# A third bank for up products, and another order of the attention steps between them

### What is the reference?

```python
for t in range(S):                        # q, k, v, alpha: (4, 8, 768, 48)
    state = alpha[:, :, t, :, None] * state + einsum('bhd,bhe->bhde', k[:, :, t], v[:, :, t])
    y[:, :, t] = einsum('bhd,bhde->bhe', q[:, :, t], state)
x = y.transpose(0, 2, 1, 3).reshape(3072, 384)
h = x @ w_in                              # (384, 2048)
g = where(h >= 1, h, where(h <= -1, 0, (h + 1) ** 2 / 4))
x = g @ w_out                             # (2048, 384)
h = x @ moe2_w_in
y = (h * clip(h + 3, 0, 6) / 6) @ moe2_w_out
```

### What was edited?

The three PSUM banks of the attention become two, and the up products get the third (`HBANKS`). Where each bank serves is redrawn: in the first unit the accumulators' banks, not yet in use, hold pairs 1 and 3 and the additions. In the other units the additions use the bank that later takes the pair's keys and scores.

The order of a pair's pieces changes. Additions and states are made a step ahead, before the pair's rows are turned; the outputs from states go among the near scores of the same pair, no longer of the next; the outputs within chunks and the next pair's additions, the pair's third step, stand behind the down product. The first unit has an order of its own (`opening`). The rows of the unit after next are spread over other slots, the copies out of the accumulators (`finish`) go from VectorE to ScalarE, and the loads are reordered to suit.

```diff
+HBANKS = 3
-    first = 0 if u != -1 else 1
-    return {first: (0, 1), 2: (2,), 3 if u != -1 else 4: (3,), 5: (4, 5, 6, 7), 6: (8,), 8: (9,), 9: (10, 11)}
+    return {1: (0, 1), 2: (2,), 4: (3,), 5: (4, 5), 6: (6, 7), 7: (8,), 8: (9, 10), 10: (11,)}
+def place(s):
+    return divmod(s - 1, 3) if 0 < s < 13 else (0, -1)

-        h_ps = ctx.enter_context(nc.psum_tensor("h_ps", [P, 2, 512], F32))
+        h_ps = ctx.enter_context(nc.psum_tensor("h_ps", [P, HBANKS, 512], F32))
-        at_ps = ctx.enter_context(nc.psum_tensor("at_ps", [P, 3, 512], F32))
-        q_ps, k_ps, y_ps = at_ps[:, 0, :], at_ps[:, 1, :], at_ps[:, 2, :]
-        add_ps, score_ps = q_ps, k_ps
+        at_ps = ctx.enter_context(nc.psum_tensor("at_ps", [P, 2, 512], F32))
+        def first_bank(n):
+            return acc_ps[:, 0, :] if n in (1, 3) else at_ps[:, 0, :]
+        def second_bank(n):
+            return acc_ps[:, 1, :] if n in (1, 3) else at_ps[:, 1, :]
+        def add_bank(n):
+            return acc_ps[:, 2, :] if n < PAIRS else at_ps[:, 1, :]
...
             def to_dims(n):
                 pe.wait_ge(s_tm, 64 * (n + 1))
-                if n:
-                    pe.wait_ge(s_st, CHUNKS * n)
-                    pe.wait_ge(s_keep, 2 * n)
-                for t, dst in ((0, q_ps), (1, k_ps)):
+                if n >= PAIRS:
+                    pe.wait_ge(s_y, 2 * n)
+                    pe.wait_ge(s_st, CHUNKS * (n + 1))
+                elif n >= 2:
+                    pe.wait_ge(s_y, 2 * (n - 1))
+                    pe.wait_ge(s_keep, 2 * (n - 1))
+                if n % PAIRS == 0:
+                    pe.wait_ge(s_DT, n // PAIRS + 1)
+                for t, dst in ((0, first_bank(n)), (1, second_bank(n))):
...
             def additions(n):
-                pe.wait_ge(s_qT, n + 1)
-                pe.wait_ge(s_q24, n + 1)
+                if n >= PAIRS:
+                    pe.wait_ge(s_keep, 2 * n)
+                elif n:
+                    pe.wait_ge(s_st, CHUNKS * n)
...
-            def products(n, k):
-                additions(n)
-                pe.wait_ge(s_kT, n + 1)
-                pe.wait_ge(s_kd, n + 1)
-                if k:
-                    inter_ready(n - 1)
-                for c in range(CHUNKS):
-                    near_scores(n, c)
-                    if k:
-                        inter(n - 1, c)
-                for c in range(CHUNKS):
-                    last = far_scores(n, c)
-                last.then_inc(s_score, 1)
-                if k:
-                    intra(n - 1)
+            def products(n):
+                pe.wait_ge(s_kd, n + 1)
+                pe.wait_ge(s_kT, n + 1)
+                pe.wait_ge(s_qT, n + 1)
+                pe.wait_ge(s_q24, n + 1)
+                for c in range(CHUNKS):
+                    far_scores(n, c)
+                pe.wait_ge(s_st, CHUNKS * (n + 1))
+                pe.wait_ge(s_q48, n + 1)
+                for c in range(CHUNKS):
+                    inter(n, c)
+                    last = near_scores(n, c)
+                last.then_inc(s_score, 1)
+            def opening(s):
+                k, part = place(s)
+                if s == 0:
+                    to_dims(0)
+                    additions(0)
+                if part == 1:
+                    products(k)
+                if part == 2:
+                    if k + 1 < PAIRS:
+                        to_dims(k + 1)
+                        additions(k + 1)
+                    intra(k)
+            def between_pairs(a, s):
+                k, part = place(s)
+                if unit_ok(a) and part == 2:
+                    intra(PAIRS * a + k)
+                    if k + 1 < PAIRS:
+                        additions(PAIRS * a + k + 1)
             def attention(u, s):
...
+                if a == 0:
+                    opening(s)
+                elif unit_ok(a):
+                    if s == 0:
+                        additions(n)
+                    if part == 0:
+                        to_dims(n)
+                    if part == 1:
+                        products(n)
...
-                if s >= 2:
-                    pe.wait_ge(s_glo, s - 1)
+                if s >= HBANKS:
+                    pe.wait_ge(s_glo, s - HBANKS + 1)
...
                 attention(u, s)
                 if u >= 0:
                     down(u * FS + s)
+                    between_pairs(u + 1, s)
...
             # VectorE
             def attention(u, s):
...
+                if a == 0:
+                    if s == 0:
+                        levels(0)
+                        states(0)
+                    if part == 1:
+                        keep(k)
+                    if part == 2 and k + 1 < PAIRS:
+                        levels(k + 1)
+                        states(k + 1)
+                elif unit_ok(a):
+                    if s == 0:
+                        states(n)
+                    if part == 0:
+                        levels(n)
+                    if part == 1:
+                        keep(n)
+                    if part == 2 and k + 1 < PAIRS:
+                        states(n + 1)
...
-                if u >= 0 and s == FS - 1:
-                    finish(u)
```

More of the change, by code:

```diff
@@ L238, in write_k @@
                 sp.wait_ge(s_kh, 5 * (b + 1))
+                if b:
+                    sp.wait_ge(s_tm, 64 * PAIRS * b)
                 write_rows(bk, d_k, s_ko)
@@ L310, in unit @@
                 if unit_ok(a):
+                    load_kS(n + 1)
                     load_tm(n + 1)
-                    load_kS(n + 1)
-                    load_tm(n + 2)
                     load_kS(n + 2)
@@ L317, in unit @@
                     load_v(n + 2)
-                    load_tm(n + 3)
+                    load_tm(n + 2)
                     load_kS(n + 3)
@@ L321, in unit @@
                     load_v(n + 3)
+                    load_tm(n + 3)
                 if unit_ok(b):
                     n = PAIRS * b
-                    write_q(b)
                     write_k(b)
                     write_e(b)
-                    load_tm(n)
-                    load_kS(n)
-                    write_S(b)
+                    write_q(b)
                     if b:
                         load_v(n)
+                    load_kS(n)
+                    load_tm(n)
+                    write_S(b)
                     load_S(n)
@@ L395, in additions @@
                 pe.wait_ge(s_v[n % 2], 32 * (n // 2 + 1))
-                pe.wait_ge(s_qT, n + 1)
-                pe.wait_ge(s_q24, n + 1)
+                if n >= PAIRS:
+                    pe.wait_ge(s_keep, 2 * n)
+                elif n:
+                    pe.wait_ge(s_st, CHUNKS * n)
                 for c in range(CHUNKS - a % HALVES):
                     for (d0, d1), (t0, t1) in zip(DROWS, TROWS):
-                        last = nc.tensor.matmul(add_ps[d0:d1, c * D:(c + 1) * D], kS[t0:t1, c, :], vv[t0:t1, n % 2, c, :],
+                        last = nc.tensor.matmul(add_bank(n)[d0:d1, c * D:(c + 1) * D], kS[t0:t1, c, :], vv[t0:t1, n % 2, c, :],
                                                 start=True, stop=True, skip_group_check=True)
@@ L406, in near_scores @@
                 for (d0, d1), (t0, t1) in zip(DROWS, TROWS):
-                    nc.tensor.matmul(score_ps[t0:t0 + 36, c * 48:c * 48 + 24], kT[d0:d1, c * 48:c * 48 + 36],
-                                     odd[d0:d1, c], start=True, stop=True, skip_group_check=True)
+                    last = nc.tensor.matmul(second_bank(n)[t0:t0 + 36, c * 48:c * 48 + 24],
+                                            kT[d0:d1, c * 48:c * 48 + 36], odd[d0:d1, c], start=True, stop=True,
+                                            skip_group_check=True)
+                return last
             def far_scores(n, c):
                 for (d0, d1), (t0, t1) in zip(DROWS, TROWS):
[L412 to L422, removed]
+                    nc.tensor.matmul(second_bank(n)[t0:t0 + 36, c * 48 + 24:c * 48 + 48], kd[d0:d1, c * 24:c * 24 + 36],
+                                     q24[d0:d1, c, :], start=True, stop=True, skip_group_check=True)
             def inter(n, c):
@@ L430, in inter @@
                     st = St[d0:d1, c, :] if c else carry[d0:d1, k, :]
-                    last = nc.tensor.matmul(y_ps[d0:d1, c * CHUNK:(c + 1) * CHUNK], st,
+                    last = nc.tensor.matmul(first_bank(n)[d0:d1, c * CHUNK:(c + 1) * CHUNK], st,
                                             q48[d0:d1, c * CHUNK:(c + 1) * CHUNK], start=c == first, stop=False,
@@ L441, in intra @@
                     for (d0, d1), (t0, t1) in zip(DROWS, TROWS):
-                        last = nc.tensor.matmul(y_ps[d0:d1, c * CHUNK:(c + 1) * CHUNK], vv[t0:t1, n % 2, c, :],
+                        last = nc.tensor.matmul(first_bank(n)[d0:d1, c * CHUNK:(c + 1) * CHUNK], vv[t0:t1, n % 2, c, :],
                                                 pT[t0:t1, n % 2, c, :], start=False, stop=True, skip_group_check=True)
```

(141 more changed lines are left out.)

16 lines of the change are left out of this document (6 added, 10 removed).

### What did one profiled run look like?

One profiled execution on the slowest core, in us unless ns is written; L12 is line 12 of the kernel. 1 busy time (PEld: TensorE's weight loads), 2 busy tenths in 40 slices (PEclk: granted clock), 3 DMA queues, 4 the chain that ended last, 5 costly groups with the idle time before them and its releaser, 6 DMA issues.

```text
span 1072.1 us, 24088 instructions
## 1 busy us (share of the span) xinstructions
PE 950.6 (89%) x9864; PEld 926.6 (86%) x9864; DVE 608.0 (57%) x1223; ACT 419.0 (39%) x801; POOL 247.0 (23%) x296
## 2 busy tenths in 40 slices
PE   0025788999999999999999999999999999999998
PEld 0024687989989989899899999999999999999998
DVE  5638568687685895868855466533433343434343
ACT  1101434535444454454454554333333333333332
POOL 5233532242322432324220143210101010101000
PEclk9999899999999999999999999999999999999999
DMA  8573761824527338354252224000000000000000
GB/s 191 139 139 59 170 116 35 187 56 118 106 57 162 60 82 156 60 133 88 48 125 58 58 67 125 1 1 24 23 1 23 1 23 1 23 1 23 1 23 23
DMA packets 164910, 74.62 MB, mean 70 GB/s; under 512 B 132864, under 2 KB 150976, under 8 KB 164800
## 3 DMA queue, kind: packets, MB, share of 16 engines
q1 hardware_dynamic: 154576, 57.15, 23.9%
q10 hardware_dynamic: 10224, 15.93, 6.6%
HBM read 51.12 MB, written 20.74 MB: 67 GB/s over the span
## 4 chain that ended last, share of the span: by engine, by line
PE 57%; DVE 3%; issue 1%; ACT 1%; ACTq 0%; DVEq 0%
PE acc_ps L481 9%; PE h_ps L481 9%; PE h_ps L483 9%; PE acc_ps L483 9%; PE h_ps L482 9%; PE acc_ps L482 9%; PE at_ps L442 1%; DVE prod L682 1%; PE at_ps L400 1%; PE at_ps L431 1%; DVE sS L686 1%; PE at_ps L412 0%; ACT g L623 0%; PE at_ps L383 0%; ACT g L626 0%
## 5 line engine op out<-in xcount | busy, mean ns | idle before, releaser
L790 DVE SCALAR_TENSOR_TENSOR h_ps<-g,h_ps 128x384 f32<-128x384 f32 x256 | 143.5, 560 | 274.5 <-ACT g L628 169.1
L543 ACT ACTIVATE g_hi<-h_ps 128x384 fp32r<-128x384 f32 x256 | 125.5, 490 | 133.5 <-DVE h_ps L790 133.0
L481 PE MATMUL h_ps<-x_hi,wa_hi 128*128 128x384 f32 x384 | 132.2, 344 | 20.3 <-DVE g_lo L796 20.2
L628 ACT ACTIVATE g<-h_ps,half_bias 128x384 f32<-128x384 f32 x128 | 74.5, 582 | 179.6 <-PE h_ps L483 179.6
L481 PE MATMUL acc_ps<-g_hi,wb_hi 128*128 128x384 f32 x384 | 136.0, 354 | 1.0 <-DVE x_mid L819 1.0
L623 ACT ACTIVATE g<-h_ps,half_bias 128x384 f32<-128x384 f32 x128 | 74.3, 581 | 148.5 <-PE h_ps L483 135.4
L483 PE MATMUL h_ps<-x_hi,wa_lo 128*128 128x384 f32 x384 | 130.4, 340 | 0.0
L482 PE MATMUL h_ps<-x_lo,wa_hi 128*128 128x384 f32 x384 | 130.3, 339 | 0.0
L483 PE MATMUL acc_ps<-g_hi,wb_lo 128*128 128x384 f32 x384 | 129.5, 337 | 0.8 <-issue 0.8
L482 PE MATMUL acc_ps<-g_lo,wb_hi 128*128 128x384 f32 x384 | 129.1, 336 | 0.0
L481 PE MATMUL acc_ps<-wa_hi,g_hi 128*128 128x384 f32 x384 | 128.7, 335 | 0.0
(11 more groups left out here) (105 smaller groups left out, 1705.8 us busy)
## 6 DMA issues: line engine op xcount, KB each, us to landing
pT<-d_p SPq DMA_DIRECT2D x32, 168.0 KB, 2.8
x_mid<-in_q ACTq DMA_DIRECT2D x32, 144.0 KB, 4.5
d_q<-x_mid SPq DMA_DIRECT2D x16, 288.0 KB, 2.5
d_k<-x_mid SPq DMA_DIRECT2D x16, 288.0 KB, 3.6
d_e<-prod SPq DMA_DIRECT2D x16, 288.0 KB, 3.3
tm<-d_q SPq DMA_DIRECT2D x64, 72.0 KB, 2.6
tm<-d_k SPq DMA_DIRECT2D x64, 72.0 KB, 2.6
kS<-d_e SPq DMA_DIRECT2D x64, 72.0 KB, 3.1
```

The source lines that it names most:

```text
L481: nc.tensor.matmul(out_ap, hi_l, hi_r, start=start, stop=False, skip_group_check=True)
L543: return nc.scalar.activation(dst, src, ACT.Copy, **kw)
L628: nc.scalar.activation(g[:, s % 2, :], h_ps[:, s % 2, 0:U], ACT.Relu, bias=half_bias[:, 1:2], scale=1.0).then_inc(s_sq, 1)
L790: nc.vector.scalar_tensor_tensor(full, g[:, s % 2, :], ops[0], full, ops[1], ops[2]).then_inc(s_g, 1)
```

### How fast was the old version?

| | us |
|---|---|
| median of 3 runs | 1073.57 (1073.18 to 1077.78) |
| profiled execution | 1073.86 |
| span of its trace | 1072.1 |
| TensorE matmul busy | 950.6 (89%) |
| TensorE weight load busy | 926.6 (86%) |
| VectorE busy | 608.0 (57%) |
| ScalarE busy | 419.0 (39%) |
| GpSimd busy | 247.0 (23%) |

### Did it help?

The edit cost 2.6% of the run time.

The changed kernel took 1102.47 us (median of 4 runs, 1100.61 to 1103.65) against 1074.03 us, a ratio of 1.0256 with a 95% interval of 1.0227 to 1.0286. The forecast was 1066 us, 1050 to 1080.

A forecast was written before the change was run, and what follows sets the result against it. TensorE was taken to bound the kernel once the dense work runs. The terms summed as 1073.6 - 22 + 17 - 3, about 1066 us, with a range of 1050 to 1080 us.

The forecast's parts named there:

- 22 us come off: TensorE's waits: with three up banks, nearly all 20.2 us for low parts go, and about 2 us for kept scores.
- 17 us of waits for states: Turning a pair's rows waits for all its states: about 0.8 us idle for three pairs in each of seven units.
- VectorE late at every pair, 1083 us: VectorE, blocked until each pair's additions end, reaches states late: 21 pairs lose 1.6 us each, not 0.8; slower 0.21.
- The opening gives 3 us back: In the opening, states and turning overlap the pair before, giving back 3 us; DRAM waits and VectorE's rows stay.

### Why was the prediction wrong?

**The main cause.** The change gave a PSUM bank that the attention had had to the up products. The additions to the states then shared a bank with the keys of the same pair, and TensorE could not turn a pair's rows before VectorE had finished that pair's states: 22.1 us of waits in 21 places where there had been none. The copies out of the accumulators, moved to ScalarE behind its issuing of loads, added 8.3 us of waits (9.3 against 1.0). Behind many of these waits the granted clock fell, and TensorE was busy 966.2 us instead of 950.6 for the same 9864 matmuls. With the bank given back to the additions alone the kernel took 1080.7 instead of 1102.5 us. With the copies also put ahead of the last loads it took 1068.0 us, with TensorE busy for 949.8 us, against 1073.5 us for the kernel before. Three banks for the up products bought 15.9 us of waits after 160 us; with two, in the new order, only about 12 come back.

**The steps that failed.** The forecast took 22 us of waits off, put 17 us of waits for states on and gave the opening 3 us back: 8 us less. The span grew by 29.6 us: TensorE's idle time by 14.0 us (121.5 to 135.5) and its busy time by 15.6. The waits for states were nearly right in sum. What failed is that the copies' move was taken as free and cost 8.3 us, that the busy time was taken as unchanged and rose by 15.6 us, and that about 13 of the 22 us came off. Between 160 and 700 us the waits make +22.1 for states, +8.3 for copies and -15.9 for low parts of up products, 14.5 us.

**"22 us come off" (20 for low parts at up products, 2 for kept scores): the step held in kind, with too large a size.** The waits of up products for low parts went from 20.2 us to none, those for kept scores from 3.9 to 2.3. But one wait of 4.6 us for a low part came up at a down product early on, and 2.5 and 1.4 us for low parts of weights, so about 13 us net came off.

**"17 us of waits for states": near in sum, wrong in make-up.** It took 0.8 us at each of 21 places. Measured were 0.53 or 0.73 us at the second and third pairs, where the chain starts as soon as the additions end, 2.07 to 2.22 us at the fourth pair of five units, where VectorE came 1.5 to 1.6 us late, and 1.35 and 1.32 us at two first pairs. That the sum came near is luck: waits of 0.53 to 0.73 us and waits of over 2 us average out. With the additions moved ahead of the outputs within chunks, the waits of the first kind went, all but one, and those at the fourth pairs stayed. So the chain's length is one cause, and VectorE's lateness another.

**"VectorE late at every pair, 1083 us": the named danger was half right.** VectorE was late at the fourth pair of five units and at two first pairs. At the fourth pairs the reason is not its amount of work, which fell (608.0 to 598.8 us busy). At each of these pairs one row product, which takes 0.95 us alone, took 2.46 us beside two GpSimd pieces that its new slot put next to it. With the additions put ahead of the outputs within chunks and the copies ahead of the last loads, moving those two pieces later cut the wait from 2.4 to 0.7 us and the time from 1091.0 to 1078.6 us. The Trainium skill, "SBUF — State Buffer", section "Who interferes with whom", says that a VectorE instruction with two SBUF inputs and a GpSimd instruction that reads SBUF exclude each other, the second standing until the first is through. The trace agrees: 2.46 us beside GpSimd, 0.96 us once it was away. Why VectorE was late at the two first pairs no run settles.

**The copies on ScalarE: a term left out.** The prediction counted the move as relief for VectorE and gave it no cost. ScalarE issues the next block's loads in a unit's last slots, 1.75 to 2.16 us a slot, and the copies stood behind the last of them, so the next unit's first down product waited up to 2.3 us, in the five units that have such loads. Putting the copies first cut these waits from 9.3 to 3.2 us. With the shared bank still there the waits for states grew by 5.7 us in return; the gain of 7.5 us then came through the clock, with three falls behind waits instead of seven and 7.7 us less busy time.

**The clock: the second term left out.** The prediction priced an idle microsecond as one microsecond. After seven of the ten waits at copies and late fourth pairs the granted clock fell from 2.4 to 1.2 GHz (in the two cases shown 0.62 and 0.59 on average over the next 4 us), and dense matmuls came 0.32 us apart instead of 0.174. In the six units after the first the granted clock was 0.97 on average and TensorE busy for 411.0 us; in the kernel before it was 1.00 and 398.8 us. The Trainium skill, "TensorE: Matmul & The Clock Gate", section "HAM oscillation — how this bites in real kernels", describes a loop that waits between bursts and pays the slow clock after each wait; the trace agrees in kind, with 15.6 us more busy time for the same matmuls.

**"The opening gives 3 us back": not seen.** The first unit ended 3.9 us later than before, at 212.7 us. TensorE's idle time up to there stayed as it was (103.1 us against 103.0): the 10.8 us of waits for scaled queries went, and the waits for rows of q and k from DRAM grew from 51.3 to 57.5 us. Its busy time up to there grew by 3.7 us, with a granted clock of 0.86 instead of 0.90 between 110 and 160 us. No run took the opening apart.

### What carries over to other kernels?

A PSUM bank moved to remove one wait has to be priced at both ends: what the buffer was hiding at its old place comes back there, and here that was dearer than what it hid at the new one. When a piece moves to another engine, look at what that engine issues just ahead of it, its DMAs included, and when a piece moves to another slot, look at what GpSimd runs beside it. Where a wait ends behind two others, taking away one brings up the next, so the swaps have to be tried together.

### What did the hardware show?

- Issuing four loads of 144 KB on ScalarE took 1.75 to 2.16 us, 0.44 to 0.54 us for one, and the copies behind them waited that long.
- Idle stretches of 1.46 to 2.27 us on TensorE, in an otherwise dense stream, were followed by a fall of the granted clock in seven cases of ten. In the two cases shown it fell from 1.00 to about 0.6 on average over the next 4 us.
- A VectorE product of 128x768 with both inputs in SBUF took 2.46 us beside two GpSimd pieces against 0.95 alone, and ended 0.8 us after the second, although that piece began 0.6 us after the product. Reductions of 128x768 that ran beside GpSimd kept their 0.95 us.
- Which of the two stands still depends on some tenths of a microsecond. With the bank given back to the additions, the same product began in the last 0.1 us of the first piece in three units; there it took 0.95 us, and the second piece 1.77 us instead of 1.0. In the kernel after it began 0.3 us into the first piece, and was the one that stood.
